# First batch: the half-swapped copy of q comes from ScalarE and VectorE instead of DMA, and some loads and one weight piece move

### What is the reference?

```python
# 1. linear attention, 8 heads of 48: state = alpha_t * state + k_t v_t^T ;  y_t = q_t state
# 2. mixture of 4 attention experts with head size 64, the best 2 experts of a token kept
for e in range(E):
    q, k, v = x @ wq[e], x @ wk[e], x @ wv[e]
    scores = scale * (q @ k.transpose(0, 2, 1))            # causal mask, softmax
    a = softmax(where(causal, -1e9, scores))
    ye = a @ v @ wo[e]
    out += gate_weight[e] * ye
# 3. layer norm and MLP: x + relu(layernorm(x) * g @ w_ch1) @ w_ch2
```

### What was edited?

In the first batch alone, every q group is followed by two more ScalarE copies (the high parts into the exchanged rows of `q_swap`) and two more VectorE subtractions (the low parts into the other rows). TensorE then waits in score tiles 0 and 4 of the first batch only for the projection counter, and the eight transfers of that batch are gone. The later batches keep their transfers. On the DMA side, the loads of the second batch's first two chunks (q, k, alpha, v) are issued only after VectorE has finished projection group 1 of the first batch. On GpSimd, the first piece of the MLP's second weight (`split(3)`) moves from directly behind the first three pieces to behind the first `weights` step; the pieces after it move by one step each, to the second `weights` step and to `mult` 1.

```diff
-            def swap_q(b, first=False):
+            def swap_q(b):
                 for x in range(EP):
-                    sp.wait_ge(s["proj_lo"], b * PROJ + groups_to(0, x, first))
+                    sp.wait_ge(s["proj_lo"], b * PROJ + groups_to(0, x, False))
...
             for c in range(NC):
+                if c == NC - LX:
+                    sp.wait_ge(s["proj_lo"], EARLY)
                 ahead(0, c, True, True)
-            swap_q(0, True)
...
-            for i in range(1, W_1 + 1):
+            for i in range(1, W_1):
                 split(i)
-            later = {("weights", n): (W_1 + 1 + n,) for n in range(len(PIECES) - W_1 - 1)}
+            later = {("weights", 0): (W_1,), ("weights", 1): (W_1 + 1,), ("mult", 1): (W_1 + 2,)}
...  # ScalarE, q or k group
                             ins = copy(qk[rows, w, 2 * x + odd, tg * GT:(tg + 1) * GT], psum[rows, proj_bank(n, b == 0), 0:GT])
+                            if w == 0 and b == 0:
+                                ins = copy(q_swap[x][HD - HD * odd:P - HD * odd, odd, tg * GT:(tg + 1) * GT],
+                                           psum[rows, proj_bank(n, b == 0), 0:GT])
...  # VectorE, q or k group
                             ins = low(qk[other, w, 2 * x + a, at], qk[rows, w, 2 * x + a, at],
                                       psum[rows, proj_bank(n, b == 0), 0:GT])
+                            if w == 0 and b == 0:
+                                ins = low(q_swap[x][rows, a, at], qk[rows, w, 2 * x + a, at],
+                                          psum[rows, proj_bank(n, b == 0), 0:GT])
...  # TensorE, score tiles 0 and 4
                         pe.wait_ge(s["proj_lo"], b * PROJ + groups_to(1, e // 2, b == 0))
-                        pe.wait_ge(s[f"q_swapped{e // 2}"], (b + 1) * 4 * 16)
+                        if b > 0:
+                            pe.wait_ge(s[f"q_swapped{e // 2}"], b * 4 * 16)
```

### What does the profiler show before the change?

The page is one execution under the profiler, slowest core; times in us unless marked ns, Lnnn a source line. Parts: engine busy times, 40 slices in busy tenths (PEclk is TensorE's granted clock), DMA queues, the critical chain, the costliest instruction groups (busy, mean ns, idle before and its releaser), DMA issues.

```text
span 749.9 us, 15836 instructions
## 1 busy us (share of the span) xinstructions
PE 714.7 (95%) x6320; PEld 636.5 (85%) x6320; DVE 426.8 (57%) x1093; ACT 256.4 (34%) x661; POOL 134.1 (18%) x192
## 2 busy tenths in 40 slices
PE   6784999999999999999999999999999999999998
PEld 5574967999898976899999996799989898789998
DVE  5973465366655666447566566645666566654222
ACT  1222565221211575322212366522212157542211
POOL 6969262010000002200000001211000000220000
PEclk9998999999999999999999999999999999999999
DMA  9998000006254300003453420000633030000000
GB/s 142 160 236 213 12 1 1 1 23 85 44 92 58 106 1 1 1 1 66 64 86 44 94 55 1 1 2 22 85 44 65 1 106 1 1 2 1 22 22 21
DMA packets 120135, 37.20 MB, mean 50 GB/s; under 512 B 114896, under 2 KB 115680, under 8 KB 120064
## 3 DMA queue, kind: packets, MB, share of 16 engines
q1 hardware_dynamic: 116320, 26.36, 22.7%
q0 software_dynamic: 3744, 9.85, 4.6%
HBM read 25.17 MB, written 4.72 MB: 40 GB/s over the span
## 4 chain that ended last, share of the span: by engine, by line
PE 79%; DVE 9%; ACT 3%; issue 2%; DMA 1%; POOL 1%; SPq 0%; POOLq 0%; DVEq 0%
PE psum L1144 21%; PE psum L1159 19%; PE psum L1048 6%; PE psum L1102 4%; PE psum L1119 4%; PE psum L1085 4%; PE psum L979 3%; PE psum L1068 2%; PE psum L1051 2%; PE psum L995 2%; PE psum L959 2%; DVE nm L855 2%; PE psum L1070 2%; DMA q_swap<-qk 1%; PE psum L1007 1%
## 5 line engine op out<-in xcount | busy, mean ns | idle before, releaser
L1144 PE MATMUL psum<-qk,w 128*128 128x256 f32 x1296 | 184.9, 287 | 0.0
L1159 PE MATMUL psum<-w,qk 128*128 128x384 f32 x864 | 178.9, 343 | 0.5 <-DVE x L912 0.5
L1144 PEld LDWEIGHTS psum<-qk,w 128*128 128x128 f32 x1296 | 168.1, 188 | 3.7 <-issue 1.9
L1159 PEld LDWEIGHTS psum<-w,qk 128*128 128x128 f32 x864 | 144.8, 188 | 4.6 <-issue 2.8
L905 DVE SCALAR_TENSOR_TENSOR qk<-psum,qk 128x256 fp32r<-128x256 f32 x144 | 60.8, 422 | 146.8 <-ACT qk L700 146.8
L700 ACT ACTIVATE qk<-psum 128x256 fp32r<-128x256 f32 x144 | 55.2, 384 | 230.4 <-PE psum L1144 230.4
L855 DVE TENSOR_REDUCE nm<-psum 128x1 f32<-128x640 f32 (+2 forms) x96 | 58.9, 617 | 32.5 <-PE psum L1073 31.7
L668 ACT ACTIVATE px<-psum,nm 128x640 f32<-128x640 f32 (+2 forms) x96 | 60.8, 634 | 32.2 <-DVE nm L855 31.9
L738 DVE TENSOR_TENSOR qk<-psum,qk 64x384 fp32r<-64x384 f32 (+1 forms) x88 | 48.9, 556 | 35.4 <-ACT qk L624 34.4
L624 ACT ACTIVATE qk<-psum 64x384 fp32r<-64x384 f32 (+1 forms) x88 | 42.9, 488 | 62.2 <-PE psum L1048 46.0
L1068 PE MATMUL psum<-qk 128*128 128x512 f32 (+3 forms) x128 | 46.8, 366 | 10.7 <-DMA q_swap<-qk 10.7
(11 more groups left out here) (125 smaller groups left out, 965.8 us busy)
## 6 DMA issues: line engine op xcount, KB each, us to landing
q_swap<-qk SPq DMA_DIRECT2D x32, 192.0 KB, 3.3
ld<-in_alpha_dram SPq DMA_DIRECT2D x24, 192.0 KB, 3.2
ld<-in_q_dram SPq DMA_DIRECT2D x24, 192.0 KB, 4.0
ld<-in_k_dram SPq DMA_DIRECT2D x24, 192.0 KB, 4.6
w_in<-in_moe_w_ch_dram POOLq DMA_DIRECT2D x6, 768.0 KB, 7.9
out_dram<-x POOLq DMA_DIRECT2D x18, 192.0 KB, 2.2
ldv<-in_v_dram SPq DMA_DIRECT2D x24, 96.0 KB, 4.3
ldv<-in_v_dram SPq DMA_DIRECT2D x24, 64.0 KB, 3.6
```

The lines of the kernel that those rows point to most:

```text
L1144: ins = mm(bank(B_UP[m % 2], MT), w1[:, wa, kt, f * P:(f + 1) * P], xnt[:, xa, kt, c0:c0 + MT], start=kt == 0 and wa == xa == HI, stop=kt ...
L1159: ins = mm(bank(B_ACC[t], DM), hid(m)[:, ha, t * P:(t + 1) * P], w2[:, wa, f, :], start=f == 0 and ha == wa == HI, stop=f == FT - 1 and wa ...
```

### How long did it take before?

| | value |
|---|---|
| median time | 751.86 us (751.81 to 752.07, 3 runs) |
| the profiled execution's own time | 751.53 us |
| span of the profiled execution | 749.9 us |
| TensorE matmul busy | 714.7 us (95% of the span) |
| VectorE, ScalarE, GpSimd busy | 426.8, 256.4, 134.1 us (57%, 34%, 18%) |
| TensorE busy in 65 to 70 us, granted clock | 0.00 of 5.00 us, 0.75 |
| TensorE busy in 70 to 75 us, granted clock | 0.56 of 5.00 us, 0.50 |
| TensorE busy in 100 to 120 us, granted clock | 20.00 of 20.00 us, 1.00 |

### What was expected?

TensorE was taken to bound the kernel, standing still 10.66 us for transfers before tile 0. Gains of 9.4 + 1.1 = 10.5 us, with 0.3 us allowed for the moved pieces, gave 741.6 us, between 740.2 and 743.8 us.

### Did it help?

The kernel now needs 1.2% less time.

| | before | after |
|---|---|---|
| median time | 751.84 us (751.81 to 752.07, 4 runs) | 742.74 us (739.35 to 744.21, 4 runs) |
| profiled execution's own time, span | 751.53, 749.9 us | 739.35, 737.9 us |
| TensorE matmul busy | 714.7 us | 710.8 us |
| VectorE, ScalarE busy | 426.8, 256.4 us | 430.2, 260.5 us |
| TensorE's wait ahead of score tile 0 | 10.66 us, for the transfers | 1.42 us, for VectorE |

The ratio is 0.9877, with a 95% interval of 0.9858 to 0.9896: the kernel became faster by 1.2%. The executions of the changed kernel spread over almost 5 us, and the profiled one is the fastest of them. Its span is therefore 12.0 us shorter, more than the 9.1 us between the medians.

The account below looks back on a forecast made before the run.

Parts of the forecast that it names:

- VectorE becomes the limit at tile 0: First mixture: VectorE must finish groups 0 to 4 before tile 0, leaving a wait of about 1.3 us.
- The forecast of 1.1 us: Behind tile 0's start, up to tile 2: the gain added to the 9.4 us from the earlier tile 0.
- 1.8 us of clock: Tile 0 and group 7, slowed at a granted clock of 0.50: about 1.8 us come back at full clock.
- 0.7 us of VectorE's backlog: Behind tile 0: group 6, tile 0's maximum and group 7 in series on VectorE take back some 0.7 us.
- The moved pieces: GpSimd: pieces of 5 us each still fit, the third in 5.50 us of idle time; 0.3 us allowed.
- The later loads: Second batch's first loads, issued later: needed only by the weaving, far behind; no cost given.
- 9.4 us up to tile 0: First mixture: tile 0 starts at about 65.0 instead of 74.44 us, 9.4 us gained.

### Why was the prediction right, and what it left out?

**Main cause.** Score tile 0 no longer waits for the DMA transfers that exchanged q's two halves of 64 rows; ScalarE and VectorE now write the exchanged copy. Counted from the start of projection group 1, tile 0 came after 20.46 us in the profile before and after 11.26 us in the profile after: 9.20 us of the gain. With only the swapped halves written by the engines, and the loads and pieces left alone, it came after 11.25 us and the kernel took 743.28 us, a ratio of 0.9883 (0.9866 to 0.9900). With only the other parts of the change, the second batch's first loads issued later and the weight pieces split later, the kernel took 759.21 us, slower by 0.9%. Counted from group 1 on, the gain is all in the swapped halves. By the medians the kernel with these alone is 1.8 us slower than the whole change in the same comparison (743.28 against 741.48 us), with overlapping single executions; whether the later loads shorten the start of the kernel by that, is open.

**The forecast of 741.6 us (740.2 to 743.8).** The medians were 742.74 us and, in a second comparison, 741.48 us, with ratios of 0.9877 and 0.9853 to the kernel before. Both lie inside the range. Single executions reached from 739.35 to 744.21 us, beyond it on either side.

**VectorE becomes the limit at tile 0.** The forecast had tile 0 start 11.0 us behind group 1, once VectorE was through five groups, with 1.3 us of waiting. The wait was 1.42 us and the distance 11.26 us. Without the added copies and subtractions the wait was gone and tile 2 came 2.3 us sooner behind group 1, which shows that this work is the price of the change. The profile names VectorE as the one that released tile 0; in the changed kernel it started q group 2 at 57.41 us, when ScalarE had finished that group's four copies, so ScalarE's added copies are a part of that price that no run separates.

**The clock behind the wait.** In the kernel before, the granted clock had fallen to 0.50, that is 1.2 instead of 2.4 GHz, while TensorE stood still, and it stayed there through tile 0 and most of the projection group behind it (0.50 from 74 to 76 us, 0.56 from 76 to 78 us). That group, group 7, took 2.63 us; in the changed kernel it took 1.80 us at a clock of 1.00. The way from tile 0 to tile 2 fell from 7.59 to 6.64 us, 0.95 us. The forecast of 1.1 us was 1.8 us of clock less 0.7 us of VectorE's backlog; with the clock up and the added work left out the stretch took 5.96 us, which makes it 1.63 and 0.68 us. A shorter wait does not always bring this credit: with the transfers kept and a wait of 2.77 us the clock still fell (0.53 from 68 to 72 us), and the same stretch took 8.36 us, longer than behind the full wait. "TensorE: Matmul & The Clock Gate" of the Trainium skill, in its part "The HAM clock gate", says that the clock has these two levels and that the place of the change between them varies from run to run of one kernel. The stretches at 0.50 and 1.00 here agree, and so do two executions of the kernel before, with a mean of 0.63 in one and 1.00 in the other from 46 to 50 us.

**The moved pieces.** The forecast allowed 0.3 us for the weight pieces that GpSimd now splits later. GpSimd's idle time ahead of the first normalisation step fell from 5.50 to 0.55 us, and up to 43 us behind tile 2, where all the moved pieces are through, the starts of VectorE's row maxima agree with those of the kernel before within 0.03 us: in their own stretch the pieces cost nothing that can be seen. From tile 2 to the end the kernel took 667.87 us before and 668.08 and 668.04 us after. With the pieces in their old place and the engines writing the swapped halves it took 667.79 us, but with the pieces moved and the transfers kept, 667.98 us. So 0.1 to 0.3 us arise later, and that they are the price of the pieces is not shown.

**The later loads.** The forecast called them harmless, since the weaving needs them only much later. In the changed kernel they are. But the reason is incomplete: SyncE issues them, one behind another, ahead of everything that stands behind them in its program. With the transfers still in place and the loads and pieces moved, SyncE issued the transfers from 73.96 us on, behind the loads (61.22 us before), tile 0 waited 17.44 us, and the kernel took 759.21 us, against 751.61 us for the kernel before. Once the transfers are gone, nothing urgent stands behind the loads.

**The sum.** 9.4 us up to tile 0, 1.1 us up to tile 2 and 0.3 us off for the pieces were forecast, 10.2 us. Measured from group 1 on, it is 9.20 + 0.95 - 0.21 = 9.94 us. That the sum comes so close has some luck in it, since it rests on the one execution that the forecast was read from: in a second profile of the kernel before, tile 0 came 17.64 us behind group 1 and tile 2 another 8.13 us behind it, and against that one the two gains are 6.38 and 1.49 us. Its own time was 747.57 us; nine of the eleven executions of that comparison took 751.88 to 753.43 us, near the 751.86 us that the forecast started from.

**What the forecast left out: the opening varies.** It took everything ahead of the first mixture as fixed. Group 1 started at 51.92 us in one profile of the changed kernel and at 55.85 us in another, and their spans differ by 3.9 us, nothing of which arises behind group 1. In the slower one TensorE waited 2.33 us for VectorE's causal masks, against 0.82 us at the same step in the faster one, and its clock was 0.50 from 48 to 50 us. Openings differ without the change too: the kernel before started group 1 at 53.98 us in one profile and at 52.25 us in another, and ran in 747.57 to 753.43 us over its later runs, though its first four stayed within 0.26 us. Its long wait does not hide this, since tile 0 came at 74.44 us in the one and at 69.89 us in the other. The 12.0 us between the first two profiled spans are 9.94 us of effect and 2.06 us of opening. Why the opening is long or short in an execution (TensorE also waits for the first loads by different amounts) was not isolated.

**Why the wait had been long.** The forecast took the transfers' landing as given. What made them slow was the fetch of three weight pieces of 768 KB each, issued by GpSimd in the same microseconds: with that fetch moved behind the splits of the first pieces (issued at 74.50 instead of 60.04 us), and the transfers kept, they landed in a median of 3.2 us instead of 9.3 us, the wait was 2.77 us, and the kernel took 744.86 us (ratio 0.9896, 0.9871 to 0.9921). "DMA: Bandwidth & Descriptors" of the Trainium skill, in the section "Issuing engines are not separate DMA queues", says that transfers of different issuing engines run on the same 16 DMA engines and share them, and this run agrees. The change removes the dependence on that traffic; it does not thin the traffic out. It beats the later fetch by 3.0 us in the stretch from group 1 to tile 2 (17.91 against 20.95 us), of which 1.7 us lie behind the start of tile 0, where the clock does not fall, and the rest is the shorter wait.

### What carries over to other kernels?

When an engine waits for a small transfer, look first at what else is in flight at its issue and at what stands ahead of it in the issuing queue: here one moved fetch brought 6.9 us where the rewrite brought 10.3 us, and twelve loads moved in front of the transfers, with the pieces split later, cost 7.6 us. Work that replaces a transfer can be priced by queueing it on the engine that must do it, group by group, with the durations of the profile; here the end of that queue was the new wait, to within 0.3 us. To judge a change of 1% in a kernel whose start varies by several microseconds, compare stretches between fixed points of the timeline, not spans.

### What did the hardware show that was not expected?

- A short wait can cost TensorE more in clock than a long one: behind 10.66 us of idle time the way from tile 0 to tile 2 took 7.59 us, behind 7.84 us it took 8.13 us and behind 2.77 us 8.36 us, against 6.65 us behind 1.42 us. It is not a matter of the wait's length alone, as behind 17.44 us it took 8.14 us. What differs is how much work falls in the slow stretch: the group behind tile 0 took 2.63 us behind the wait of 10.66 us and 3.19 us behind the waits of 2.77, 7.84 and 17.44 us.
- The same idle time does not always bring the clock down. At the same step of the opening, the two profiles of the kernel before show 2.10 us of waiting each; in one the clock was 0.63 on the mean of the 4 us from 46 to 50 us, in the other 1.00 (the third number from the end of each row):

```profile
46.00:50.00 4.00, 4.00 (x70) 3.25 (x72) 2.41 (x5) 1.23 (x2) 0.20 (x1) 0.63 1.03 375
```

```profile
46.00:50.00 4.00, 4.00 (x79) 3.48 (x71) 3.02 (x7) 1.22 (x2) 0.99 (x1) 1.00 1.07 362
```

- In the run with the loads moved ahead of the transfers, the issue of a 192 KB load on SyncE took 0.37 to 0.61 us when little was in flight, and 4.63 and 3.50 us beside the weight fetch; the load right behind these two took 0.58 us beside the same fetch. What makes an issue long was not isolated.
